# Cumulative decays of a complex linear attention, run as two chains of 64 steps from the middle of each 128-token chunk

**Profile.** How to read it: one execution, slowest core, us unless ns; L and a number is a source line. 1 busy time by engine, 2 the same in 40 slices (tenths; PEclk the granted TensorE clock), 3 DMA queues, 4 the chain that set the end, 5 groups by cost and what they waited for, 6 DMA issues and landing times.

```text
span 1005.3 us, 15151 instructions
## 1 busy us (share of the span) xinstructions
PE 814.9 (81%) x5092; PEld 733.6 (73%) x5092; DVE 641.0 (64%) x1106; ACT 477.9 (48%) x780; POOL 87.0 (9%) x121
## 2 busy tenths in 40 slices
PE   2445350498988888499999869999999999999998
PEld 1222220387878787489999859999989999999997
DVE  5888888898999885768778645443343433433433
ACT  8575754676777653546556423333233333333221
POOL 3000000300000001224334320000000000000000
PEclk9665555699999999589999969999999999999999
DMA  8710101577777877756776430010010100000000
GB/s 253 225 17 12 18 12 18 144 211 220 229 241 218 237 211 263 267 196 229 254 256 216 167 118 1 1 63 1 0 63 0 60 2 0 32 1 1 32 1 32
DMA packets 84785, 113.68 MB, mean 113 GB/s; under 512 B 34784, under 2 KB 57568, under 8 KB 84352
## 3 DMA queue, kind: packets, MB, share of 16 engines
q1 hardware_dynamic: 81280, 102.43, 33.4%
q0 software_dynamic: 3456, 10.62, 3.2%
HBM read 73.56 MB, written 17.69 MB: 91 GB/s over the span
## 4 chain that ended last, share of the span: by engine, by line
PE 74%; DVE 11%; issue 7%; DMA 4%; SPq 2%; DVEq 1%; ACT 1%; POOL 0%; ACTq 0%; POOLq 0%
PE psD L1623 8%; PE psD L1622 8%; PE psD L1624 8%; DVE tv L1075 5%; PE psT L1622 5%; PE psT L1623 5%; PE psT L1624 5%; PE psS L1622 5%; PE psS L1623 5%; PE psS L1624 4%; PE psS L1535 4%; PE psD L1499 3%; DMA A<-in_decay 3%; DVE A L1077 2%; PE psY L1523 2%
## 5 line engine op out<-in xcount | busy, mean ns | idle before, releaser
L1437 DVE TENSOR_TENSOR r<-rl 128x512 f32<-128x512 f32 x96 | 66.5, 693 | 159.3 <-ACT rl L1034 159.3
L1034 ACT ACTIVATE rl<-psD 128x512 f32<-128x512 f32 x96 | 57.4, 598 | 200.1 <-PE psD L1624 199.1
L1622 PE MATMUL psD<-xlT_hi,wi_hi 128*128 128x512 f32 x288 | 115.6, 401 | 2.7 <-DMA xl<-final 2.7
L1623 PE MATMUL psD<-xlT_lo,wi_hi 128*128 128x512 f32 x288 | 114.4, 397 | 0.0
L1624 PE MATMUL psD<-xlT_hi,wi_lo 128*128 128x512 f32 x288 | 113.6, 394 | 0.0
L1164 DVE TENSOR_TENSOR h_lo<-r,h_hi 128x512 fp32r<-128x512 f32 x96 | 66.4, 692 | 66.0 <-ACT h_hi L1037 66.0
L1037 ACT CAST h_hi<-r 128x512 fp32r<-128x512 f32 x96 | 59.6, 621 | 72.8 <-DVE r L1437 72.8
L1535 PE MATMUL psS<-Qt,Kt 128*128 128x128 f32 x384 | 52.0, 292 | 23.4 <-issue 23.2
L1467 PE MATMUL psT<-sq,ident 128*128 128x512 f32 (+1 forms) x56 | 31.7, 746 | 47.0 <-ACT sq L798 47.0
L1535 PEld LDWEIGHTS psS<-Qt,Kt 128*128 128x128 f32 x384 | 47.9, 203 | 28.1 <-issue 28.1
L1623 PE MATMUL psT<-wo_lo,h_hi 128*128 128x384 f32 x192 | 64.8, 338 | 0.0
(11 more groups left out here) (218 smaller groups left out, 1999.3 us busy)
## 6 DMA issues: line engine op xcount, KB each, us to landing
w1r<-in_moe_w SPq DMA_DIRECT2D x9, 1536.0 KB, 6.8
w2r<-in_moe_w SPq DMA_DIRECT2D x8, 1536.0 KB, 8.3
A<-in_decay SPq DMA_DIRECT2D x16, 576.0 KB, 4.7
Kt<-Ku SPq DMA_DIRECT2D x88, 96.0 KB, 2.6
Qt<-Qu SPq DMA_DIRECT2D x88, 96.0 KB, 2.7
ks<-in_k SPq DMA_DIRECT2D x24, 256.0 KB, 3.2
qs<-in_q SPq DMA_DIRECT2D x24, 256.0 KB, 3.1
vs<-in_v SPq DMA_DIRECT2D x24, 256.0 KB, 3.1
```

The costliest lines, as they stand in the source:

```text
L1034: nc.scalar.activation(rl[:, :], bank[4 + n % 2], ACT.Relu).then_inc(s_rl, 1)
L1437: dve.tensor_tensor(r2[:, n % 2, :], rl[:, :], rl[:, :], ALU.mult).then_inc(s_r2, 1)
L1622: pe.matmul(out, left[0], right[0], start=first, stop=False)
L1623: pe.matmul(out, left[0], right[1], start=False, stop=False)
```

**Old kernel.**

| what | value |
|---|---|
| median of three runs | 1007.01 us (1002.37 to 1009.78) |
| the profiled execution | 1007.06 us, span 1005.3 us |
| TensorE busy, share of the span | 814.9 us, 81% |
| VectorE busy | 641.0 us, 64% |
| ScalarE busy | 477.9 us, 48% |
| stage 1, until the last step of the chain | about 0 to 177 us |
| stage 2, the chunks | about 177 to 400 us |
| experts and dense layer | about 400 to 1005 us |

**Computes.**

```python
B, H, S, D = q.shape                      # 4, 8, 768, 48
mag = np.sqrt(a_re * a_re + a_im * a_im)
scale = np.minimum(mag, 0.999) / (mag + 1e-06)
a_re_n, a_im_n = (a_re * scale, a_im * scale)
for t in range(S):
    ar, ai = (a_re_n[:, :, t, :, None], a_im_n[:, :, t, :, None])
    new_re = ar * S_re - ai * S_im
    new_im = ar * S_im + ai * S_re
    kv = np.einsum('bhd,bhe->bhde', k[:, :, t], v[:, :, t])
    S_re, S_im = (new_re + kv, new_im)
    y[:, :, t] = np.einsum('bhd,bhde->bhe', q[:, :, t], S_re)
...
x = _moe_ref(x, w_skip, w_gate, w1, w2)   # 3072 tokens, 384 -> 1024 -> 384
h = np.maximum(x @ w_in, 0.0)             # 384 -> 2048
y = h * h @ w_out                         # 2048 -> 384
```

**Modification.** The 128 tokens of a chunk become two halves of 64, and the cumulative products run outward from the middle of the chunk, as two chains that advance together in one pair of instructions. In the first half the product runs backward, so there the keys are multiplied by it and the queries divided. The host lays the first half out reversed; it also hands over `over` (what is divided: queries of the first half, keys of the second) and `under` (what is multiplied). Both scaled sets go into one buffer, `QKu`, which has two copies, and are stacked by one set of transfers into `QKt` in place of two. The outputs of the first half are turned back when they leave PSUM. The product over a whole chunk, which the carried state needs, is formed on GpSimd from the two halves (`ends_of`). A block is now 4 steps of both halves, and ScalarE's work for a block is queued in another order, with `square` one block further ahead.

```diff
-TB = 8
-NBLK = C // TB
+L = C // 2
+TB = 4
+NBLK = L // TB
+SB = 8
+SBLK = C // SB
...
-PRE = C - 2 * TB
-BLK = 2 * TB * DC
-WIDE = 2 * TB * COLS
+PRE = L - 2 * TB
+HB = TB * DC
+BLK = 4 * HB
+SPREAD = 8
...
-        A = alloc(zero, "A", [P, C + 1, 2, DC])
-        A2 = alloc(zero, "A2", [P, C, 2, RC])
+        A = alloc(zero, "A", [P, 2 * L + 4, 2, DC])
+        A2 = alloc(zero, "A2", [P, 2 * L + 4, 2, RC])
...
-            tv = alloc(one, "tv", [P, 2, 2, DC])
...
+            X = alloc(one, "X", [P, 2, TB, 8, DC])
+            tv = alloc(one, "tv", [P, 2, 2, 2, DC])
...
-            Ku = alloc(two, "Ku", [P, 2, W])
-            Qu = alloc(two, "Qu", [P, 2, W])
-            Kt = alloc(two, "Kt", [P, 2, 2, PAIRS, C])
-            Qt = alloc(two, "Qt", [P, 2, 2, PAIRS, C])
+            QKu = alloc(two, "QKu", [P, 2, 2, 2 * PAIRS, 2, L])
+            QKt = alloc(two, "QKt", [P, 2, 2, PAIRS, 4, L])
...
-        squares = [psT[:, :, :].rearrange("p a b -> p (a b)"), psS[:, :, :, :].rearrange("p h c t -> p (h c t)")]
+        sums = [psT[:, :, :].rearrange("p (h a) b -> p h (a b)", h=2), psS[:, :, :, :].rearrange("p h c t -> p h (c t)")]
+        sums = [x[:, :, 0:HB] for x in sums]
+        chain = A[:, 0:2 * L + 2].rearrange("p (h r) s c -> p h r s c", h=2)
...
+            x, n = (A, i) if i < DT else (A2, i - DT)
+            x = x[:, :].rearrange("p (h r) s c -> p h r s c", h=2)
+            return x[:, :, t0:t1, 0:2, n * PAIRS:(n + 1) * PAIRS].rearrange("p h t s c -> p s c h t")
+
+        def keys_of(u, h, c):
+            return QKt[:, u, h, c, 1:3, :].rearrange("p b t -> p (b t)")
+
+        def queries_of(u, h, c):
+            return QKt[:, u, h, c, 0::3, :]
+
+        def halves_of(x):
+            return x.rearrange("p (b t) -> p b t", b=2)
...
-                sp.dma_start(decays(b), decay[:, b * BLK:(b + 1) * BLK].rearrange("p (t s c) -> p t s c", t=TB, s=2)
+                sp.dma_start(decays(b).rearrange("p h t s c -> p h (t s c)"),
+                             decay[:, b * BLK:(b + 1) * BLK].rearrange("p (h x) -> p h x", h=2)
                              ).then_inc(s_raw[b % 2], 16)
...
+            def stack(i):
                 u = i % 2
-                sp.wait_ge(s_qu, i + 1)
+                sp.wait_ge(s_uu, i + 1)
+                sp.wait_ge(s_ou, i + 1)
                 if i >= 2:
+                    sp.wait_ge(s_tr, updates(i - 2))
                     sp.wait_ge(s_sc, i - 1)
                     if carries(i - 2):
                         sp.wait_ge(s_cr, carries(i - 2))
                 for h in range(2):
                     for s in range(2):
-                        sp.dma_start(Qt[lanes(s, i), u, h].rearrange("p c t -> p (c t)"), Qu[lanes(h, i), s, :]
-                                     ).then_inc(s_qr[u], 16)
-
...
+                        sp.dma_start(QKt[lanes(s, i), u, h].rearrange("p c b t -> p (c b t)"),
+                                     QKu[lanes(h, i), u, s].rearrange("p a x t -> p (a x t)")).then_inc(s_qk[u], 16)
...
+                sp.wait_ge(s_pv, 2 * SPREAD * (b + 1))
+                for x in range(2):
+                    t = slice(x * (L + 1) + b * SPREAD + 1, x * (L + 1) + (b + 1) * SPREAD + 1)
+                    for h in range(2):
+                        for g in range(3):
+                            sp.dma_start(A2[HALF * h + 16 * g:HALF * h + 16 * (g + 1), t, :, :],
+                                         A[HALF * h + D:HALF * (h + 1), t, :, g * RC:(g + 1) * RC]).then_inc(s_mv, 16)
...
+            load_under(2)
+            load_over(2)
+            stack(0)
...
                 for i in range(NT):
...
-                    if i + 2 < NT:
-                        stack_k(i + 2)
...
                     if i + 2 < NT:
-                        stack_q(i + 2)
+                        stack(i + 2)
...
+            for h in range(2):
+                gp.memset(chain[:, h, 0, 0, :], 1.0)
+                gp.memset(chain[:, h, 0, 1, :], 0.0)
...
+            def ends_of(x, wide_, first, n):
+
+                w = wide_ - PAIRS
+                last, lead = x[:, 2 * L + 1, :, 0:w], x[:, L, :, PAIRS:wide_]
+                m, q = em[:, :, :, 0:w], 3 * (n // 8)
+                if n:
+                    gp.wait_ge(s_ends, n)
+                gp.tensor_tensor(m[:, 0], last, lead, ALU.mult)
+                gp.tensor_tensor(m[:, 1], last, lead[:, ::-1], ALU.mult).then_inc(s_em, 1)
+                gp.wait_ge(s_em, q + 1)
+                gp.tensor_tensor(eb[:, 0, 0:w], m[:, 0, 0], m[:, 0, 1], ALU.add).then_inc(s_em, 1)
+                gp.tensor_tensor(eb[:, 1, 0:w], m[:, 1, 1], m[:, 1, 0], ALU.subtract).then_inc(s_em, 1)
+                gp.wait_ge(s_em, q + 3)
...
-                nc.scalar.activation(sq[:, u].rearrange("p s (t c) -> p t s c", t=TB), decays(b),
-                                     ACT.Square).then_inc(s_sq, 1)
+                nc.scalar.activation(sq[:, u], decays(b).rearrange("p h t s c -> p h (t s c)"), ACT.Square).then_inc(s_sq, 1)
...
-                nc.scalar.activation(x[:, :, 0, 1, :], x[:, :, 0, 0, :], ACT.Copy).then_inc(s_an, 1)
-                nc.scalar.activation(x[:, :, 1, 1, :], x[:, :, 1, 0, :], ACT.Copy, scale=-1.0).then_inc(s_an, 1)
+                nc.scalar.activation(x[:, :, 1:4:2, :], x[:, :, 0:3:2, :], ACT.Copy).then_inc(s_an, 1)
+                nc.scalar.activation(x[:, :, 4:8:3, :], x[:, :, 5:7, :], ACT.Copy, scale=-1.0).then_inc(s_an, 1)
 
             def block_(b, u, more):
-                if not (known(b) and b == 0):
-                    sines(b, u)
                 if more >= 1:
                     root(b + 2, u)
+                sines(b + 1, 1 - u)
+                if more >= 1:
                     factor(b + 2, u)
                 if more >= 2:
-                    square(b + 3, 1 - u)
+                    square(b + 4, u)
...
+            square(3, 1)
             block_(0, 0, 2)
...
+                    act.copy(xT[:, :, 0:L], psY[:, :, 0:L][:, :, ::-1])
+                    act.copy(xT[:, :, L:C], psY[:, :, L:C]).then_inc(s_xT, 1)
...
-                    dve.tensor_tensor(X[:, u, :, :, 0, :], decays(b), bc(nrm[:, u].rearrange("p (t c) -> p t c", t=TB), 2, 2),
-                                      ALU.mult).then_inc(s_im, 1)
+                    for h in range(2):
+                        to = X[:, u, :, 0:6:5, :] if h == 0 else X[:, u, :, 2:7:4, :]
+                        last = dve.tensor_tensor(to, decays(b)[:, h], bc(nrm[:, u, h].rearrange("p (t c) -> p t c", t=TB), 2, 2),
+                                                 ALU.mult)
+                    last.then_inc(s_im, 1)
 
             def step(t, u, j, first):
 
-                pre = A[:, bass.ds(t, 1), 0:2, :].rearrange("p o s c -> p (o s) c")
-                dst = A[:, bass.ds(t + 1, 1), 0:2, :].rearrange("p o s c -> p (o s) c")
+                pre, dst = chain[:, :, bass.ds(t, 1)], chain[:, :, bass.ds(t + 1, 1)]
                 if not first:
                     dve.wait_ge(s_pv, 2 * t)
-                dve.tensor_tensor(tv[:, :, :, :], bc(pre, 1, 2), X[:, u, j], ALU.mult).then_inc(s_pv, 1)
+                dve.tensor_tensor(tv[:, :].rearrange("p w h s c -> p w h (s c)"),
+                                  bc(pre.rearrange("p h o s c -> p h (o s c)"), 1, 2),
+                                  X[:, u, j].rearrange("p (w h s) c -> p w h (s c)", w=2, h=2), ALU.mult).then_inc(s_pv, 1)
                 dve.wait_ge(s_pv, 2 * t + 1)
-                dve.tensor_tensor(dst, tv[:, 0], tv[:, 1, ::-1], ALU.add).then_inc(s_pv, 1)
+                dve.tensor_tensor(dst.rearrange("p h o s c -> p h (o s) c"), tv[:, 0], tv[:, 1, :, ::-1], ALU.add
+                                  ).then_inc(s_pv, 1)
...
                     if known(b) and b == 0:
-                        norm(j // 4 + 1, 1 - j // 4, j % 4)
-                    elif more and j % 2 == 1:
-                        norm(b + 2, u, j // 2)
+                        for part in ((0,), (1, 2), (3,), ())[j]:
+                            norm(1, 1, part)
+                    elif known(b) and b == 1:
+                        for part in range(2):
+                            norm(2 + j // 2, j // 2, j % 2 * 2 + part)
+                    elif more:
+                        norm(b + 2, u, j)
...
                 if i >= 1:
...
-            def keys(i):
+            def scaled(i, x, kind, done):
+                u = i % 2
+                if i >= 2:
+                    dve.wait_ge(s_qk[u], 64 * (i // 2))
+                dve.tensor_tensor(QKu[:, u, :, :, kind, :], Pc[:, i % 3].rearrange("p s (a t) -> p s a t", t=L),
+                                  bc(x.rearrange("p (a t) -> p a t", t=L), 1, 2), ALU.mult).then_inc(done, 1)
+
+            def overs(i):
                 dve.wait_ge(s_kin, i + 1)
-                if i >= 1:
-                    dve.wait_ge(s_kr[(i - 1) % 2], 64 * ((i - 1) // 2 + 1))
-                dve.tensor_tensor(Ku[:, :, :], Pc[:, i % 3], bc(kin[:, :], 1, 2), ALU.mult).then_inc(s_ku, 1)
-
```

(131 more changed lines are left out.)

140 lines of the change are left out of this document (64 added, 76 removed).

**Outcome.** New time over old: 1.0144, so slower.

The changed kernel takes 1020.57 us (median of 4 runs, 1016.24 to 1022.26) where the kernel before takes 1007.43 us (4 runs): a ratio of 1.0144, 95% interval 1.0111 to 1.0178. It is 1.4% slower; the profiled spans are 1019.0 and 1005.3 us.

The account below looks back on a forecast made before the run. The prediction took VectorE's dependent chain of 128 steps to bound stage 1. Its terms, 28 - 3 + 6, gave about 31 us of gain from 1007.43 us, later stages unchanged: 976 us, range 961 to 989.

Parts of the forecast that it names:

- the chain of cumulative products: Stage 1, VectorE: two steps go from 1.84 to 1.36 us, 64 times; after small losses the stage is 28 us shorter.
- the hand-over: From stage 1 to the chunks: more transfers and two loads before stacking make the first transposition 2 to 4 us later.
- stage 2: Two buffer copies end VectorE's 12.4 us wait over 21 chunks; despite keys stacked later, 6 us of gain.
- strongest case for a slower kernel: Stage 2: joint stacking delays the transposition 2 us in 24 chunks, 48 us, about 1030 us; chance of slower 0.03.

**Why the prediction was wrong.**

The forecast was 976 us, 961 to 989, with a chance of 0.03 for slower; measured were 1020.57 us beside 1007.43, ratio 1.0144 (1.0111 to 1.0178).

**Right: the chain of cumulative products.** Two steps as one pair of instructions of twice the width were to save 28 us of stage 1. The chain ended at 148.67 us in place of 176.72, 28.05 us earlier. The price was read from another VectorE instruction of the new width, 751 ns for 576 elements, and the new product took 751 ns; the new sum took 458 ns for a forecast of 455. The trace of the kernel before has 308, 455 and 751 ns for 144, 288 and 576 elements, so that halving the instructions saved a fixed part of some 160 ns each. The Trainium skill, page "VectorE: DVE Perf Modes", section "The TRN2 errata — SBUF-src ops pay a fixed extra latency per instruction", states the same for operands read from SBUF: a cost per instruction, which many small tiles pay each time; the trace agrees.

**Nearly right: the hand-over.** A start of the chunks 2 to 4 us later behind the chain was forecast, for more small transfers and two loads ahead of the stacking, and it was 4.3 us: the first transposition of keys came 16.2 us behind the chain's end in place of 11.9. The forecast reason gave 1.9 us, the later start of the stacking. The other 2.5 us it did not count: the joined transfers took 7.2 us from the first issue to the transposition in place of 4.7.

**Wrong in sign: stage 2.** The step that failed is the 6 us of gain counted there. It took VectorE's wait for a single buffer, 12.4 us over 21 chunks, as the thing to be won, and saw the later stacking of the keys as a risk that would stay small. The wait did go, but from one chunk's mask (VectorE's product that masks the scores) to the next it took 10.17 us in place of 8.57, 37 us over 23 chunks, against 24 us won until the first mask. The forecast had named this as its strongest case for a slower kernel (TensorE waiting 2 us in each of 24 chunks, 1030 us), and TensorE's wait came near it, 45.6 us in all. What was not done was to compare the lateness with the slack of the keys in the timeline: in the chunk read from it they landed only about 1.1 us before TensorE came to them.

**The main cause** is the way of the keys from VectorE to TensorE, which became longer at two places, beyond its slack. First, because keys and queries exchange roles in one half, a chunk's keys are complete only behind both multiplications of VectorE, 7.0 us behind the mask in place of 4.1. Second, they travel with the queries in four transfers of 192 KB in place of four of 96 KB, and TensorE waits for all: 6.8 us from the first issue, where the keys before were landed within about 5.0. Of the 2.9 and 1.8 us that this adds the slack took up 1.9: before, the finished keys lay 0.7 us until the queue came to them, and 1.1 us until TensorE did. TensorE waited 45.6 us for the keys in all, in place of 1.3. Behind a late transposition come ScalarE's copy, gathering and squaring in fixed order, and behind these VectorE's next mask, so that a late key comes back two chunks later: this circle, from a mask to the mask two chunks on, measured 20.75 us in place of 17.51, which is the 1.6 us per chunk. Of the 3.2 us, 2.8 are the later start of the transposition and 0.8 its longer time (1.85 us for 1.04); behind it 0.4 us were made up.

The runs show that it takes both places. With the undivided multiplication done one chunk ahead and all else as changed, the kernel took 994.55 us (ratio to before 0.9879, 0.9840 to 0.9918). With the keys stacked first, in 96 KB transfers of their own, and the late start left as it is, it took 986.73 us (0.9792, 0.9746 to 0.9839). The old kernel with its keys held back until both multiplications were done, in its small transfers, took 1012.25 us beside 1005.69. A chunk took 8.97, 8.88 and 8.87 us in these three: taking away either place brings back most of the loss, and one place alone costs little.

**A third delay did not decide.** The joint buffer is also released later, when TensorE has used its queries for the carried state; in the changed kernel the queue waited 46.7 us for that, at 14 stackings. A third copy of the buffer, which takes this wait away, left the kernel at 1025.76 us. With the third copy and the earlier multiplication together it took 991.66 us, close to the earlier multiplication alone; in the chunk read there the stacking started 4.9 us behind the mask, and the large transfers still took 6.8 us. From one release to the next the keys go through the same transfers, and with the keys stacked first the queue's wait for the release fell to 2.2 us. That this is why the smaller transfers gave back the most is argued from these waits and not tested alone.

**The clock made it dearer.** TensorE's granted clock over the stage was 0.90 in place of 0.98 of its full 2.4 GHz. The eight transpositions of a chunk took 1.09 us in some chunks and up to 1.97 us in others; those behind waits of near 6 us, in which the engine had stood idle, were of the long kind, while behind waits of 1.9 to 2.4 us both kinds occur. With nearly as many matmul records in both windows (1742 and 1745), TensorE was busy 15.8 us longer. In the runs the clock goes with TensorE's wait for the keys: 0.97 at 19.2 us of waiting (keys stacked first), 0.94 at 24.2 (earlier multiplication), 0.90 at 45.6 (the change), 0.86 at 46.3 (third copy). That the waiting lowered the clock is argued from this order; no run changed one without the other.

What stays open: whether the gain of the smaller transfers is that of half the size, or that TensorE no longer waits for the queries, was not separated, as the run with the keys first changed both. Why the third copy alone gained nothing is shown only as far as its waits and its lower clock go. The kernel with the keys first still takes 8.88 us per chunk, 0.3 us more than before.

**What to carry to other kernels.**

Where buffers or transfers of two tensors are joined, ask when the more urgent of them was complete before and when it will be, and how long before its reader it landed; that slack, read from one timeline, decides, not the sum of the waits in the list. Two delays on one path may each nearly fit into the slack and together overrun it, so an experiment that takes away one of them shows nearly the whole loss as its own; run both, and put each alone into the old kernel as well (here only the late start was). And a wait on an engine with a fixed order is handed on to whatever stands behind it: here a late transposition held ScalarE's square of a later chunk, and through it VectorE's mask.

**What the runs showed of the hardware that was not expected.**

In the median a transfer of 192 KB between partitions took 3.8 us from issue to landing and one of 96 KB 2.5 us, and the queue needed 3.2 us to issue four of the large, 2.4 us of the small kind. So half the number of transfers saved 1.6 us of issue per chunk but gave the first use of the data 1.8 us later; the issue time was not what bound, since the kernel with eight small transfers was 34 us faster than the one with four large.

In the looped part of the chain a sum that depends on its product waited 0.155 us at 288 and 144 elements and 0.157 us at 576 and 288 (14.9 us over 96, and 6.9 over 44): the wait did not grow with the width, so one wide chain of two saves it as well. In the last steps, which stand outside the loop, the gap was 0.03 us in both kernels (176.38 to 176.41 us before, 148.18 to 148.21 after).
